# Local attention in steps of 128 queries: scores in four array quarters, division ahead of the transposes, values stationary

**Profiler page.** How to read it: one execution, slowest core, us unless ns; L and a number is a source line. 1 busy time by engine, 2 the same in 40 slices (tenths; PEclk the granted TensorE clock), 3 DMA queues, 4 the chain that set the end, 5 groups by cost and what they waited for, 6 DMA issues and landing times.

```text
span 465.4 us, 7400 instructions
## 1 busy us (share of the span) xinstructions
PE 447.2 (96%) x2956; PEld 385.1 (83%) x2956; DVE 188.8 (41%) x417; ACT 169.9 (37%) x373; POOL 62.2 (13%) x63
## 2 busy tenths in 40 slices
PE   0999999999999999999999999999999999999996
PEld 0788988889888988898988888888888888888885
DVE  6687465864567375463244343211111111111110
ACT  1586046655776147664232222213111113111112
POOL 4386300000000502000243330000000000000000
PEclk9999999999999999999999999999999999999999
DMA  8985029400355136000032521002000002000002
GB/s 235 251 227 133 2 68 272 137 1 7 91 136 161 74 81 192 1 1 1 14 123 68 162 58 32 0 1 90 1 0 0 1 1 92 0 0 1 0 1 90
DMA packets 25346, 32.65 MB, mean 70 GB/s; under 512 B 14720, under 2 KB 14736, under 8 KB 25312
## 3 DMA queue, kind: packets, MB, share of 16 engines
q1 hardware_dynamic: 24656, 29.57, 22.5%
q0 software_dynamic: 656, 2.60, 1.9%
HBM read 25.87 MB, written 3.15 MB: 62 GB/s over the span
## 4 chain that ended last, share of the span: by engine, by line
PE 90%; ACT 3%; DMA 2%; DVE 2%; SPq 1%; issue 1%; ACTq 0%; DVEq 0%
PE ps L914 21%; PE ps L915 21%; PE ps L913 21%; PE ps L980 7%; PE ps L868 4%; PE ps L968 4%; PE ps L895 3%; PE ps L953 2%; PE ps L881 2%; DMA vT<-in_v_cols 2%; PE ps L907 2%; PE ps L954 2%; PE ps L988 1%; SPq L300 1%; PE ps L871 1%
## 5 line engine op out<-in xcount | busy, mean ns | idle before, releaser
L770 DVE SCALAR_TENSOR_TENSOR h_lo<-ps,h_hi 128x512 fp32r<-128x512 f32 x48 | 33.2, 691 | 140.5 <-ACT h_hi L532 139.8
L532 ACT ACTIVATE h_hi<-ps 128x512 fp32r<-128x512 f32 x48 | 28.8, 600 | 143.1 <-PE ps L915 142.8
L915 PE MATMUL ps<-h_hi,w2b_lo 128*128 128x512 f32 x156 | 61.4, 393 | 0.0
L914 PE MATMUL ps<-h_lo,w2b_hi 128*128 128x512 f32 x156 | 61.3, 393 | 0.0
L913 PE MATMUL ps<-h_hi,w2b_hi 128*128 128x512 f32 x156 | 60.7, 389 | 0.0
L980 PE MATMUL ps<-v_exp,probsT 128*128 128x65 f32 x336 | 43.2, 270 | 0.0
L980 PEld LDWEIGHTS ps<-v_exp,probsT 128*128 128x128 f32 x336 | 41.1, 192 | 0.4
L722 DVE TENSOR_REDUCE neg_max<-ps 128x1 f32<-128x768 f32 (+5 forms) x48 | 29.5, 621 | 23.5 <-PE ps L956 23.2
L868 PE MATMUL ps<-k_win,q_bd 128*128 128x120 f32 x192 | 28.1, 293 | 10.8 <-DVE k_win L621 10.8
L914 PE MATMUL ps<-y_lo,wf_hi 128*128 128x512 f32 x96 | 38.1, 397 | 0.0
L913 PE MATMUL ps<-y_hi,wf_hi 128*128 128x512 f32 x96 | 38.0, 396 | 0.0
(11 more groups left out here) (134 smaller groups left out, 856.0 us busy)
## 6 DMA issues: line engine op xcount, KB each, us to landing
v_win<-in_v_rows SPq DMA_DIRECT2D x24, 195.0 KB, 2.8
stage<-in_w_up SPq DMA_DIRECT2D x8, 512.0 KB, 3.9
w_stage<-in_w_down SPq DMA_DIRECT2D x16, 256.0 KB, 3.9
kT<-in_k_cols SPq DMA_DIRECT2D x8, 400.0 KB, 5.7
q_bd<-in_q_tiles SPq DMA_DIRECT2D x48, 64.0 KB, 4.3
vT<-in_v_cols SPq DMA_DIRECT2D x8, 384.0 KB, 5.9
q_b<-q_a SPq DMA_DIRECT2D x16, 192.0 KB, 3.2
out_t<-out_sb SPq DMA_DIRECT2D x12, 256.0 KB, 2.0
```

Source lines behind the costliest of these rows:

```text
L532: nc.scalar.activation(h_hi[:, n % 2, :], bank(4 + n % 2), ACT.Relu).then_inc(h_hi_made, 1)
L770: nc.vector.scalar_tensor_tensor(h_lo[:, n % 2, :], bank(4 + n % 2), 0.0, h_hi[:, n % 2, :], ALU.max, ALU.subtract).then_inc(h_ready, 1)
L914: mm(out, w_hi, x_lo, start=False, stop=False, skip_group_check=True)
L915: return mm(out, w_lo, x_hi, start=False, stop=stop, skip_group_check=True)
```

**Timings so far.**

- median of three runs: 467.01 us
- the profiled execution: 467.21 us
- its span: 465.4 us
- TensorE busy: 447.2 us (96%)
- TensorE weight loads: 385.1 us (83%)
- VectorE busy: 188.8 us (41%)
- ScalarE busy: 169.9 us (37%)
- GpSimd busy: 62.2 us (13%)
- granted TensorE clock: 1.00
- chain that ended last: 90% TensorE, 3% ScalarE, 2% DMA, 2% VectorE

**Computes.**

```python
# B, H, S, D = 2, 8, 768, 64; block, window = 32, 16; nb = 24
k_sum = k.reshape(B, H, nb, block, D).max(axis=3)
v_sum = v.reshape(B, H, nb, block, D).mean(axis=3)
scores_l = scale * np.matmul(q, k.transpose(0, 1, 3, 2))
mask_l = np.abs(pos[:, None] - pos[None, :]) < window
scores_s = scale * np.einsum('bhsd,bhnd->bhsn', q, k_sum) + np.log(block)
scores_all = np.concatenate([np.where(mask_l, scores_l, -1e9), scores_s], axis=-1)
a = np.exp(scores_all - np.max(scores_all, axis=-1, keepdims=True))
a = a / (np.sum(a, axis=-1, keepdims=True) + 1e-09)
x = np.matmul(a, np.concatenate([v, v_sum], axis=2))   # heads side by side: (B, S, 512)
# then: 4 experts of causal attention on x with top-2 gates (w_gate, wq, wk, wv, wo),
# then: u = x + mixing over tokens (U, V, rank 32); out = u + relu(u @ w_ch1) @ w_ch2
```

**Patch.** Local attention goes in 6 steps of 128 queries. Scores: queries come as `qT` (two heads of a pair above one another), and each head (`par`) and half of 64 queries is a matmul of its own on a 64x64 quarter of the array; the two heads of a pair go to two banks. log(32) is added to the block scores by a small matmul, so the values need no column of 32. The sums are reduced by VectorE from the exponentials, and the probabilities are divided ahead of the transpose: in batch 0 the even heads by GpSimd, between its weight items, and the odd heads by VectorE; in batch 1 both by GpSimd. The values are now the stationary side, so the product comes out transposed as the experts read it, and the second transpose is gone. The expert projections in batch 0 come after all local steps, in batch 1 four of them within. The copies of their values move from VectorE to ScalarE. All queries of a batch load ahead of `vT`, and the sums over `vT` stand together at the end of VectorE's first step. The diff, cut:

```diff
 # SyncE, batch_loads
-                for step in range(NT + 3):
...
+                for part, (t0, t1) in enumerate(((0, HALF), (HALF, S))):
+                    sp.dma_start(qT[:, :, t0:t1], q_cols[b, :, :, t0:t1].rearrange("r p s -> p r s")
+                                 ).then_inc(q_loaded[part], 16)
+                if b > 0:
+                    sp.wait_ge(qk_done, b * 2 * GQK)
+                for p in range(PAIRS):
+                    sp.dma_start(vT[:, p, :], v_cols[b, p]).then_inc(vcols_loaded[p], 16)
 # GpSimd
+            def normalise(b, m, par):
+                pool.wait_ge(rden_made, b * NI + m + 1)
+                view = local_probs[:, m % 2, par, :, :]
+                nc.gpsimd.tensor_tensor(view, view, rden[:, m % 2, par, :].unsqueeze(2).to_broadcast([P, PAIRS, KEYS]),
+                                        ALU.mult).then_inc(normed, 1)
...
                 if i + 2 < len(items):
                     load_item(i + 2)
+                normalise(0, i, 0)
...
+            for m in range(NI):
+                for par in range(PAR):
+                    normalise(1, m, par)
 # VectorE
+            def local_sums(b, m):
+                for par in range(PAR):
+                    dve.wait_ge(probs_ready, b * NI * PAR + PAR * m + par + 1)
+                    nc.vector.tensor_reduce(den[:, m % 2, par, :], local_probs[:, m % 2, par, :, :], AX.X, ALU.add
+                                            ).then_inc(den_summed, 1)
+                dve.wait_ge(den_summed, PAR * (b * NI + m + 1))
+                nc.vector.tensor_scalar_add(den[:, m % 2, :, :], den[:, m % 2, :, :], EPS).then_inc(den_made, 1)
+                dve.wait_ge(den_made, b * NI + m + 1)
+                nc.vector.reciprocal(rden[:, m % 2, :, :], den[:, m % 2, :, :]).then_inc(rden_made, 1)
+                if b == 0:
+                    dve.wait_ge(rden_made, b * NI + m + 1)
+                    view = local_probs[:, m % 2, 1, :, :]
+                    nc.vector.tensor_tensor(view, view, rden[:, m % 2, 1, :].unsqueeze(2).to_broadcast([P, PAIRS, KEYS]),
+                                            ALU.mult).then_inc(normed_odd, 1)
...
+                for step in range(NI + 3):
+                    if b > 0 and step >= 5:
+                        expert_logits(b, step - 5)
+                    if 0 <= step - 1 < NI and not (b > 0 and step == 1):
+                        local_sums(b, step - 1)
+                    if step < NI and not (b > 0 and step < 2):
+                        local_max(b, step, 0)
+                        local_max(b, step, 1)
+                    if 0 <= step - 3 < NI:
+                        x_low(b, step - 3)
+                    if step + 1 < NI and not (b > 0 and step < 2):
+                        key_window(b, 2 * step + 2)
+                        key_window(b, 2 * step + 3)
                     if step == 0 and b == 0:
+                        for p in range(PAIRS):
+                            value_sums(b, p)
 # TensorE, local_scores
                 for p in range(PAIRS):
-                    mm(bank(t % 2, KEYS * p, KEYS * p + KEYS), q_bd[:, s, p, :], k_win[:, t % 2, p, :],
-                       start=(p == 0), stop=False, skip_group_check=True)
+                    for par, half in ((0, 0), (1, 1), (0, 1), (1, 0)):
+                        mm(bank(score_bank(m, par), KEYS * p, KEYS * p + KEYS)[QT * half:QT * half + QT, :],
+                           qT[D * par:D * par + D, p, P * m + QT * half:P * m + QT * half + QT],
+                           k_win[D * par:D * par + D, (2 * m + half) % K_RING, p, :],
+                           start=(p == 0), stop=False, skip_group_check=True)
...
+                    mm(full.rearrange("p (c k) -> p c k", c=PAIRS)[:, :, WK:KEYS], first_rows[:],
+                       log_block[:].unsqueeze(1).to_broadcast([P, PAIRS, NBLK]),
+                       start=False, stop=True, skip_group_check=True).then_inc(scores_done, 1)
 # TensorE, local_values
                 for p in range(PAIRS):
-                    for par in range(2):
-                        last = mm(bank(4 + t % 2, DV * p, DV * p + DV)[QT * par:QT * par + QT, :],
-                                  probsT[0:KEYS, t % 2, P * p + QT * par:P * p + QT * par + QT],
-                                  v_win[0:KEYS, s, 2 * p + par, :], start=True, stop=True)
+                    for half in range(2):
+                        for par in range(PAR):
+                            o = P * p + QT * half
+                            last = mm(bank(6, o, o + QT)[D * par:D * par + D, :],
+                                      v_win[0:KEYS, (2 * m + half) % V_RING, 2 * p + par, :],
+                                      local_probsT[0:KEYS, par, p, QT * half:QT * half + QT], start=True, stop=True)
-            def x_transpose(b, t):
...
 # TensorE, order
+                for step in range(NI + 2):
+                    if step == 2:
...
+                        sum_rows(b)
+                    if 0 <= step - 2 < NI:
+                        local_transpose(b, step - 2)
+                    if step < NI and not (b > 0 and step < 2):
                         local_scores(b, step)
+                    if b > 0 and step >= 4:
+                        expert_values(b, step - 4)
+                    if 0 <= step - 2 < NI:
+                        if step == 2:
+                            pe.wait_ge(summary_values, V_RING * (b + 1))
+                        local_values(b, step - 2)
+                if b == 0:
+                    pe.wait_ge(weights_split, 1)
+                for i in range(0 if b == 0 else 4, NI - 1):
+                    expert_values(b, i)
                 queries_keys(b, 0, 0, TA)
                 expert_values(b, NI - 1)
...
                 if b + 1 < B:
                     local_scores(b + 1, 0)
+                    finish_tiles(b, range(NI - 2))
                     local_scores(b + 1, 1)
-                    finish_tiles(b, range(NI - 2))
                     finish_tiles(b, range(NI - 2, NI))
-                    local_transpose(b + 1, 0)
-                    local_scores(b + 1, 2)
```

More of the change, by code:

```diff
@@ L1 @@
+import math
+import struct
 from contextlib import ExitStack
@@ L27 @@
 NI = S // P
+PAR = 2
 GQK = E
@@ L44 @@
 SCALE = D ** -0.5
-Q_RING = 4
-V_RING = 3
+K_RING = 4
+V_RING = 4
 UNITS = NI * E
@@ L170, in build @@
         k_s = expert.place("k_s", [P, E, S], F32R)
+        probs_at = expert.at
         probs = expert.place("probs", [P, 2, S], F32)
         probsT = expert.place("probsT", [P, 2, S], F32)
+        expert_at, expert.at = expert.at, probs_at
+        local_probs = expert.place("local_probs", [P, 2, PAR, PAIRS, KEYS], F32)
+        local_probsT = expert.place("local_probsT", [P, PAR, PAIRS, P], F32)
+        assert expert.at <= expert_at
+        expert.at = expert_at
         y_all = expert.place("y_all", [P, NI, E, D], F32)
         v_exp = expert.place("v_exp", [P, NI, E, DV], F32)
-        x_tok = sb("x_tok", [P, 2, PAIRS, D], F32)
         expert.again()
@@ L212, in quad_bank, with mix_bank, y_bank, score_bank @@
         def quad_bank(q):
-            return 6 + q % 2
+            return 7 - q % 2
+        def mix_bank(b):
+            return 7 if b + 1 < B else 3
+        def y_bank(j):
+            return (4, 6, 5)[j]
+        def score_bank(m, par):
+            return 2 * (m % 2) + par
+        def v_bank(b, i):
+            return (7, 1)[i % 2] if b == 0 else (7, 7, 7, 1, 7, 1)[i]
         def q_bank(pair):
@@ L247, in build @@
         vcols_loaded = [sem(f"vcols_loaded{p}") for p in range(PAIRS)]
-        q_loaded = [sem(f"q_loaded{s}") for s in range(Q_RING)]
+        q_loaded = [sem(f"q_loaded{s}") for s in range(2)]
         vwin_loaded = [sem(f"vwin_loaded{s}") for s in range(V_RING)]
@@ L287, in batch_loads @@
                 if b > 0:
-                    sp.wait_ge(local_done, b)
+                    sp.wait_ge(scores_done, b * NI * PAR)
+                    sp.wait_ge(local_pv_done, b * NI)
                 for p in range(PAIRS):
                     sp.dma_start(kT[:, p, :], k_cols[b, p]).then_inc(keys_loaded[p], 16)
-                sp.wait_ge(queries_zeroed, Q_RING)
-                for step in range(NT + 3):
[L293 to L297, removed]
-                        for par in range(2):
[L299 to L314, removed]
+                for part, (t0, t1) in enumerate(((0, HALF), (HALF, S))):
[5 more added lines that the diff above has]
+                    sp.dma_start(vT[:, p, :], v_cols[b, p]).then_inc(vcols_loaded[p], 16)
+                for t in range(NT):
+                    if t >= V_RING:
+                        sp.wait_ge(local_pv_done, b * NI + t // 2 - 1)
+                    sp.dma_start(v_win[0:WK, t % V_RING, :, :], v_rows[b, QT * t:QT * t + WK, :]
+                                 ).then_inc(vwin_loaded[t % V_RING], 16)
             def swap_halves(b, e):
@@ L541, in _ @@
             for b in range(B):
[L542 to L550, removed]
```

(98 more changed lines are left out.)

280 lines of the change are left out of this document (112 added, 168 removed).

**Forecast.** TensorE was taken as the bound. Batch 0's expert queries starting about 4 us later, against batch 1 some 7 us shorter less 2 at the boundary, summed to -1 to -2 us: 465.5 us, range 460 to 473.

**Effect.** Slower: a run takes 2.8% more time than it did.

The changed kernel takes 479.89 us, the median of four runs (478.59 to 482.84), beside 467.11 us for the kernel before (466.73 to 468.37): a ratio of 1.0278, 95% interval 1.0226 to 1.0329. It is 12.8 us slower. The profiled execution, the longest of the four at 482.84 us, has a span of 481.0 us, against 465.4 before.

A forecast was written before the change was run, and what follows sets the result against it.

The forecast's parts named there:

- What bounds the kernel before: Batch 0's local attention: TensorE back to back, 2.51 us per 64 queries; VectorE busy 7.80 of 10 us.
- TensorE's new work, about 3.8 us for 128 queries: Local steps: TensorE falls from 5.02 to about 3.8 us per 128 queries, with scores about 1.2 instead of 1.78.
- The time of a step was taken as the busiest engine's sum: Local steps: TensorE about 3.8 us, VectorE about 4.5 in batch 0 and 3.9 in batch 1, per 128 queries.
- 4.4 us a step in batch 0 and 4.3 in batch 1: Length of a local step of 128 queries; in batch 1 three or four projections fill TensorE's gaps.
- VectorE's 4.5 us a step in batch 0: VectorE per 128 queries, from about 3.9: adds two sums of 0.65 and half the division, less the old normalisation.
- Values start about 8 us later: Batch 0's first values start about 8 us later; at about 4.4 us a step they end near 49.5 us.
- a later transfer of the values' columns: Batch 0's start: all queries load ahead of vT, about 1 MB more, some 3 us, and values wait for its sums.
- GpSimd's split ahead of its first division: Batch 0's start: GpSimd splits a weight item before its first division, a reason for values starting about 8 us later.
- Five projections of 7.2 us behind batch 0's steps: Five expert projections, 7.2 us, no longer interleaved, follow batch 0's values; expert queries start about 4 us later than before.
- Batch 1 shorter by some 7 us, less 2 at the boundary: Batch 1's local steps: weights are there, some 7 us shorter, less 2 at the boundary with batch 0.
- The strongest way to the other side: VectorE, slowed by GpSimd, over 5 us a step in batch 0; batch 1 gains only 2; 472 us; slower 0.37.
- The sign: Whole kernel, faster or slower than before: faster had chance 0.49, within 0.2% 0.14, slower 0.37.

**Why the prediction was wrong.**

The forecast was 465.5 us (460 to 473), a small gain; the time was 479.89 us, 12.8 us slower than before. **The main cause is the division ahead of the transposes, with the sums that it needs.** With sums and division left out, in a kernel that otherwise differs from the changed one only in the order of VectorE's steps, the time was 466.1 us; with that order and the division it was 478.75, 11.8 us above the kernel before. The 12.65 us between them cover this whole loss. The run leaves the work out and does not move it, so it shows what sums and division cost at this place, and not what another place would cost.

- **What bounds the kernel before: right.** Its local steps were TensorE work without a gap, 2.51 us for 64 queries. The division lay behind the values, and only the transposes of x, two steps later, needed it.
- **TensorE's new work, about 3.8 us for 128 queries: right.** At the higher clock level the scores take 0.98 us, the transposes 1.02 and the values 1.15; with band and log(32) it is some 3.6. After waits the same transposes took up to 1.96 us and the same values up to 1.98; from 50 to 60 us, where such values lie, the granted clock was 0.52, nearly the lower level.
- **The time of a step was taken as the busiest engine's sum: the step that failed.** The prediction gave 4.4 us a step in batch 0 and 4.3 in batch 1. Between the first and the last values of batch 0 the steps took 5.6 us in the mean, and batch 1's 5.1, with turns of 5.5; batch 0's expert queries began 14.2 us later than before, not about 4. No engine's sum sets this by itself: VectorE was busy for 9.82 of 10 us from 30 to 40 us, but taking 3.3 us of that from it moved the time by only 1.5 us. The new order makes one path of scores, row maxima, exponentials, sums, division, transposes, copy and values, and it crosses four engines. Each engine runs its program in order with work of neighbouring steps between, and that closes the path into loops: 5.5 us a turn in batch 1, and 5.2 and 6.6 us in batch 0 of two of the edited kernels. There are only six steps a batch, so the long path is also paid at the start and at the end of the batch: without sums and division the first values of batch 0 came 3.8 us earlier, and the last step's way from scores to values was 9.1 us long instead of 12.7.
- **Why single repairs did not help.** Moving the low half of x (what is left of x behind its rounded high half) ahead of sums and maxima on VectorE gave 484.8 us, since it then waited for its high half, which ScalarE makes behind the exponentials. Between sums and maxima it gave 478.75, and shortened batch 1's local stage by some 2 us in the traces. Taking the key windows from VectorE in batch 0 cut its busy time from 9.82 to 6.56 of 10 us and gave 478.4; both together gave 478.45, with a turn of 5.24 us from row maxima through exponentials, sums and division to the next maxima. Filling TensorE's waits with idle matmuls held the clock at 1.00 from 40 us on and gave 478.2. None of these gains of 1.1 to 1.7 us is clear of the noise. As far as the traces show, each takes one link out, and the next loop is nearly as long; only without the division are they all short enough (4.5 us a step).
- **VectorE's 4.5 us a step in batch 0: undersized.** One turn of its work was 6.15 us (30.12 to 36.27). The missing term is the pair of key windows, 0.62 us alone and about 2.2 beside GpSimd's subtraction. Without that load on VectorE the kernel took 478.4 us, 1.5 us less and within the noise, so this term was wrong but not decisive.
- **"Values start about 8 us later": right in size (29.27 against 20.80 us), in part by luck.** The prediction had two reasons, a later transfer of the values' columns and GpSimd's split ahead of its first division. The first did not happen: the column blocks were all there at 17.96 us, earlier than before (18.46), not 3 us later. The second did, and behind it stood what the prediction had not: transposes of 1.96 us instead of 1.02, and scores that waited for a key window and took 1.88 us. Without sums and division the values began at 25.73 us. The sum behind it does not come out either: from 28.8 us (8 behind 20.80), five steps of 4.4 us bring the last values to 50.8 us, and the prediction had them end near 49.5.
- **Five projections of 7.2 us behind batch 0's steps: right.** With VectorE's order changed and the clock high again they took 7.3 us (58.57 to 65.84). In the changed kernel it was 7.8 (57.34 to 67.16 us, less the values' 1.98), with its first matmuls slower.
- **Batch 1 shorter by some 7 us, less 2 at the boundary: wrong.** It came out 1.6 us longer, and 2.8 us shorter (40.7 against 43.5 us) once the division was gone and the order changed. From its first scores to its first values it took 16.9 us instead of 11.3, so the boundary cost 5.5 us and not 2; from there to the expert queries it gained 3.9 us and not 7. Without sums and division, and with that order, the gain was 7.0 us and the boundary still cost 4.1; what holds it there was not tried.
- **The strongest way to the other side** named VectorE slowed by GpSimd and steps over 5 us in batch 0, with 472 us. The sign, the steps over 5 us and the key windows slowed by GpSimd came. But slower VectorE work was not the main cause, and batch 1 lost 1.6 us where even this rival had it gain 2, so the end was undersized by 8 us.

What stays open: how much of the 12.65 us is the time that sums and division take on VectorE and GpSimd, and how much the place in the path. Dividing behind the values, with quarter scores and stationary values kept, was not tried, nor were the idle matmuls together with a lighter VectorE. The rest of the change (quarter scores, stationary values, no second transpose) brings next to nothing by itself: without sums and division, that is, with less work than the task needs, the ratio to the kernel before was 0.9974, and its interval (0.9949 to 0.9999) ends just under 1.

**What to carry to other kernels.**

Where one engine works without a gap, its savings count only until the path from step to step becomes the bound; before costing a change by each engine's sum, follow one step through all engines and add the work of neighbouring steps that stands ahead of it in each program. Moving a normalisation from behind the product, off the path, to a place on it can cost more than the transposes that the move saves: here it saved 0.74 us of transposes for 128 queries and put sums, reciprocal and division (about 2.2 us on VectorE alone in batch 0: 1.13, 0.18, 0.21, 0.66) between the exponentials and TensorE. When repairs of single waits each move nothing, take a whole stage of the path out instead; that found the cause.

**What the runs showed of the hardware.**

The key windows, a multiplication by a constant from SBUF to SBUF on VectorE, are held up when they meet GpSimd's subtraction, and the pair then ends about 0.2 us behind it. The timeline of the changed kernel, a pair alone (GpSimd idle), a pair beside GpSimd, and GpSimd's subtraction:

```profile
14.24 0.62 DVE L686 TENSOR_SCALAR k_win<-kT 128x384 f32<-128x384 f32 x2
...
30.03 2.24 DVE L686 TENSOR_SCALAR k_win<-kT 128x384 f32<-128x384 f32 x2
...
30.23 1.83 POOL L427 TENSOR_TENSOR win_lo<-stage,win_hi 128x772 fp32r<-128x772 f32 x1
```

An addition to 8 elements that met the subtraction took 1.48 us and ended with it, beside 0.17 at other times. A product of two SBUF tiles in place of the constant stood just as long (2.65 us a pair beside a subtraction of 2.19); the sums, reductions with one input, kept their 0.65 us. GpSimd's division of 128x480 took about 0.97 us alone and up to 1.45 when VectorE's division of the other heads ran beside it. The Trainium skill says so in "SBUF — State Buffer", section "Who interferes with whom": VectorE's scalar operations in a two-port mode, and its operations with two SBUF inputs against a GpSimd instruction that reads SBUF, share a port pair with GpSimd that one side holds for a whole instruction, and reductions never do. The trace agrees on who is held up and who is not, in all three, with the numbers above; that the scalar operations here ran in the two-port mode, no run shows. The second of the three fits that the product form did not help.

Quarters of the array did run side by side: 32 passes of 120 columns on 64x64 quarters took 0.98 us, where 16 passes on the whole array, for the same queries, took 1.78. In the traces four passes on quarters start within 20 ns and the next four 102 ns later, while passes on the whole array start 112 ns apart.
